# Building the first layer's up-weight sums from blocks already on the chip, and placing VectorE work in odd blocks

### What is the reference?

```python
# q, k, v: (8, 8, 576, 64); x: (4608, 512); w_gate, w_val: (512, 1536); w_out: (1536, 512)
def _attn_ref(q, k, v):                       # attention within chunks of 64 tokens
    scores = 1/sqrt(64) * q_c @ k_c.T         # per chunk and head
    attn = exp(scores - max(scores))
    attn = attn / (sum(attn) + 1e-09)
    return attn @ v_c
def _moe_ref(x, w_gate, w_val, w_out):
    g = x @ w_gate
    return (g / (1 + exp(-g)) * (x @ w_val)) @ w_out
def _moe2_ref(x, w_gate, w_val, w_out, rms_g):
    return _moe_ref(x / sqrt(mean(x * x) + 1e-06) * rms_g, w_gate, w_val, w_out)
def reference(...):                           # attention, layer 0, then layer 1
    return _moe2_ref(_moe_ref(attn_out), ...)
```

### What does the change do?

All 24 up sums of layer 0 (two halves of 12 steps) are now preps 0 to 23, made in the odd stage. They have no load: a new GpSimd function, `sum_odd_up`, computes both halves at once (four operations of 128 x 256) from `ow_raw`, the raw blocks that tile 0 loads for its own matmuls. The low parts of those blocks overwrite `ow_raw`, so `split_up_lo` now waits for the sums on both engines. All 12 down sums of layer 0, seven of which were preps of blocks 0 to 9 before, now load in or after the last odd step (preps 24 to 35). Layer 1's 72 preps come four to every two blocks in place of two to every block, at fixed steps: the VectorE low parts (steps 8 and 9 counted from an even block) fall in odd blocks. The low part of hidden block "22" goes from VectorE to GpSimd at step 4 of even blocks. The root-mean-square steps of layer 1's input get a table of places (`NORM_STEPS`) in place of two start offsets, with VectorE's parts in blocks whose f is odd. The loads of the first two down weights for the pair blocks come later.

```diff
-NORM_AT = (10, 37)
+NORM_STEPS = {
+    "square": (((1, 3), (1, 5), (2, 3), (2, 4), (2, 5), (3, 1), (3, 1)), ((6, 2), (6, 3), (6, 4), (6, 5), (6, 5), (7, 1), (7, 1))),
+    "high": (((3, 2),), ((7, 2),)), "low": (((3, 3),), ((7, 3),)), "sum": (((3, 5),), ((7, 5),)), "root": (((3, 6),), ((7, 6),)),
+    "invert": (((5, 1), (5, 2), (5, 2), (5, 3)), ((9, 0), (9, 1), (9, 2), (9, 2))),
+    "normalize": (((5, 4), (5, 5), (5, 6), (5, 6)), ((9, 3), (9, 4), (9, 5), (9, 5))),
+}
...
-H_LO_DVE = {"S1": 1, "S2": 2, "12": 3, "S4": 4, "22": 5}
-H_LO_POOL = {"11": 1, "S3": 2}
+H_LO_DVE = {"S1": 1, "S2": 2, "12": 3, "S4": 4}
+H_LO_POOL = {"11": 1, "S3": 2, "22": 3}
...
-PREP = [p for f in range(6) for p in up_sums(0, f)] + down_sums(0, 0, 1, 2, 3, 4)
-ODD_PREPS = len(PREP)
-PREP += up_sums(0, 6) + up_sums(0, 7) + down_sums(0, 5) + up_sums(0, 8) + down_sums(0, 6) + up_sums(0, 9) + down_sums(0, 7)
-PREP += up_sums(0, 10) + down_sums(0, 8) + up_sums(0, 11) + down_sums(0, 9, 10, 11)
+PREP = [p for f in range(FC) for p in up_sums(0, f)] + down_sums(0, *range(FC))
+FROM_ODD, ODD_LOADS = 2 * FC, (24, 25)
 for f_ in range(FC):
     for kind_, c_ in (("u", 0), ("u", 1), ("d", 0)):
         PREP += [(1, kind_, f_, c_, False), (1, kind_, f_, c_, True)]
-ODD_PREP_COUNTS = (2, 2, 1, 2, 1, 2, 1, 2, 1, 2, 1, 0)
-ODD_PREP_AT = [list(range(sum(ODD_PREP_COUNTS[:f]), sum(ODD_PREP_COUNTS[:f + 1]))) for f in range(FC)]
-PREP_AT = {n: tuple(range(ODD_PREPS + 2 * n, min(ODD_PREPS + 2 * n + 2, 36))) for n in range(10)}
-PREP_BLOCKS = [n for q, fs in ((1, range(1, 10)), (2, range(1, 10)), (3, range(10)), (4, range(8))) for n in (FC * q + f for f in fs)]
-PREP_AT.update({n: (36 + 2 * m, 36 + 2 * m + 1) for m, n in enumerate(PREP_BLOCKS)})
 PREP_RING = 4
-PREP_LOAD, PREP_SUM, PREP_HI, PREP_LO, PREP_STORE = (2, 2), (None, 8), (5, 10), (6, 11), (7, 12)
+PREP_PERIODS = [FC * q + f for q, fs in ((1, range(0, 10, 2)), (2, range(0, 10, 2)), (3, range(0, 10, 2)), (4, (2, 4, 6))) for f in fs]
+
+
+def prep_steps():
+
+
+
+    steps = {}
+    for k in range(FROM_ODD, len(PREP)):
+        if k in ODD_LOADS:
+            n, e = 0, k - ODD_LOADS[0]
+            at = (None, 1, 3, 4, 5)
+        elif k < 36:
+            n, e = divmod(k - ODD_LOADS[1] - 1, 2)
+            at = (2, 8, 10, 11, 12)
+        else:
+            (m, nth), e = divmod(k - 36, 4), 0
+            n = PREP_PERIODS[m]
+            at = ((1, None, 5, 8, 10), (1, 3, 6, 9, 11), (2, None, 6, 9, 11), (2, 4, 7, 10, 12))[nth]
+        steps[k] = [None if a is None else 7 * n + a + e for a in at]
+    return steps
+
+
+PREP_STEPS = prep_steps()
+PREP_LOAD, PREP_SUM, PREP_HI, PREP_LO, PREP_STORE = range(5)
 PREP_STORED = [16 * sum(1 + p[4] for p in PREP[k % PREP_RING:k + 1:PREP_RING]) for k in range(len(PREP))]
-PREP_SUMS = [4 * sum(p[4] for p in PREP[:k + 1]) for k in range(len(PREP))]
+PREP_LOADED = [16 * sum(j >= FROM_ODD for j in range(k % PREP_RING, k + 1, PREP_RING)) for k in range(len(PREP))]
+PREP_SUMS = [8 * (k // 2 + 1) if k < FROM_ODD else 4 * sum(p[4] for p in PREP[:k + 1]) for k in range(len(PREP))]
 
 
...
-
-            ks = []
-            for begin in (n - 2, n - 1, n):
-                for e, k in enumerate(PREP_AT.get(begin, ())):
-                    at = stage[PREP[k][4]]
-                    if at is not None and 7 * begin + at + e == 7 * n + i:
-                        ks.append(k)
-            return ks
+            return [k for k, steps in PREP_STEPS.items() if steps[stage] == 7 * n + i]
...
+                for k in (2 * f, 2 * f + 1):
+                    store_prep(k)
                 if f == FC - 1:
-                    load_down(DOWN_PAIRS)
-                for k in ODD_PREP_AT[f]:
-                    load_prep(k)
+                    for k in ODD_LOADS:
+                        load_prep(k)
                 if f + 1 < 2 * UNITS:
                     load_qk(UNITS + f + 1)
                     load_v(UNITS + f + 1)
-                if f:
-                    for k in ODD_PREP_AT[f - 1]:
...
                     if (n, i) == (0, 3):
-                        load_down(DOWN_PAIRS + 1)
                         store_odd(0)
-                    if i == 1 and n >= 3:
+                    if (n, i) == (1, 3):
+                        load_down(DOWN_PAIRS)
+                    if i == 1 and n >= 2:
...
@@ -820,6 +836,7 @@
             def split_up_lo(f):
                 slot = f % ODD_RING
                 dve.wait_ge(wu_hi, f + 1)
+                dve.wait_ge(prep_sums, PREP_SUMS[2 * f])
                 dve.tensor_tensor(ow[:, slot, 0, 1, :, :], ow_raw[:, slot, 0, 1, :, :], ow[:, slot, 0, 0, :, :].bitcast(fp32),
                                   ALU.subtract).then_inc(wu_lo_dve, 1)
 
...
                     divide(u - 1)
-            split_up_lo(0)
             for u in range(UNITS):
+                if u == 2:
+                    split_up_lo(0)
                 odd_x_low(u)
 
             for f in range(FC):
...
                     split_up_lo(f + 1)
-                if f:
-                    for k in ODD_PREP_AT[f - 1]:
-                        if k % 2 == 0:
-                            split_prep_lo(k)
+                if f == 0:
+                    split_prep_lo(0)
                 if f % 2 == 0:
                     split_down_lo(f // 2)
                 odd_product(0, f)
                 if f < 2 * UNITS:
                     divide(UNITS + f)
                 odd_low(0, f)
+                if f + 1 < FC:
+                    split_prep_lo(2 * f + 2)
                 for j in {10: (0,), 11: (2,)}.get(f, ()):
                     split_x_lo(0, j)
...
                         split_h_lo(g, "S4")
-                    if h_now and i == 6:
...
@@ -1193,6 +1210,8 @@
                 if (u, r) in ((2, 0), (1, 1)):
                     split_up_hi(r)
             split_down_hi(0)
+            for k in (0, 1):
+                split_prep_hi(k)
 
             for f in range(FC):
                 odd_act(0, f)
@@ -1203,8 +1222,9 @@
                 if 1 <= f <= 2 * UNITS:
                     turn(UNITS + f - 1)
                 odd_high(0, f)
-                for k in ODD_PREP_AT[f]:
-                    split_prep_hi(k)
+                if f + 1 < FC:
+                    for k in (2 * f + 2, 2 * f + 3):
+                        split_prep_hi(k)
                 if 1 <= f <= 2 * UNITS:
                     keep_x(UNITS + f - 1)
                 if f + 2 < FC:
...
@@ -1295,6 +1315,7 @@
             def split_up_lo(f):
                 slot = f % ODD_RING
                 pool.wait_ge(wu_hi, f + 1)
+                pool.wait_ge(prep_sums, PREP_SUMS[2 * f])
                 pool.tensor_tensor(ow[:, slot, 1, 1, :, :], ow_raw[:, slot, 1, 1, :, :], ow[:, slot, 1, 0, :, :].bitcast(fp32),
                                    ALU.subtract).then_inc(wu_lo_pool, 1)
 
@@ -1309,7 +1330,7 @@
                     return
                 at = lambda of: prep_buf(k)[2][:, BLOCK_AT[of], :]
                 done = PREP_SUMS[k] - 4
-                pool.wait_ge(prep_loaded[k % PREP_RING], 16 * (k // PREP_RING + 1))
+                pool.wait_ge(prep_loaded[k % PREP_RING], PREP_LOADED[k])
                 pool.tensor_tensor(at("11"), at("12"), at("11"), ALU.subtract).then_inc(prep_sums, 1)
                 pool.wait_ge(prep_sums, done + 1)
                 pool.tensor_tensor(at("12"), at("22"), at("12"), ALU.subtract).then_inc(prep_sums, 1)
@@ -1317,6 +1338,21 @@
                 pool.tensor_tensor(at("22"), at("22"), at("11"), ALU.subtract).then_inc(prep_sums, 1)
                 pool.wait_ge(prep_sums, done + 3)
                 pool.tensor_tensor(at("21"), at("21"), at("22"), ALU.subtract).then_inc(prep_sums, 1)
+
+            def sum_odd_up(f):
+                slot, b = f % ODD_RING, 2 * f % PREP_RING
+                of = lambda name: ow_raw[:, slot, :, 1, BLOCK_AT[name], :]
+                to = lambda name: prep_raw[:, b:b + 2, 1, BLOCK_AT[name], :]
+                pool.wait_ge(ow_loaded[slot], 16 * (f // ODD_RING + 1))
+                for k in (2 * f, 2 * f + 1):
+                    if k >= PREP_RING:
+                        pool.wait_ge(prep_stored[k % PREP_RING], PREP_STORED[k - PREP_RING])
+                pool.tensor_tensor(to("11"), of("12"), of("11"), ALU.subtract).then_inc(prep_sums, 2)
+                pool.tensor_tensor(to("12"), of("22"), of("12"), ALU.subtract).then_inc(prep_sums, 2)
+                pool.wait_ge(prep_sums, 8 * f + 2)
+                pool.tensor_tensor(to("22"), of("22"), to("11"), ALU.subtract).then_inc(prep_sums, 2)
+                pool.wait_ge(prep_sums, 8 * f + 6)
+                pool.tensor_tensor(to("21"), of("21"), to("22"), ALU.subtract).then_inc(prep_sums, 2)
 
             def split_prep_lo(k):
                 hi, lo, raw = prep_buf(k)
...
                 scale_probs(u)
-                if u == 1:
-                    split_up_lo(0)
+            sum_odd_up(0)
+            split_up_lo(0)
             split_down_lo(0)
+            sum_odd_up(1)
 
```

(55 more changed lines are left out.)

### What does the profiler show before the change?

One profiled execution on the slowest core, in us unless ns is written; L12 is line 12 of the kernel. 1 busy time (PEld: TensorE's weight loads), 2 busy tenths in 40 slices (PEclk: granted clock), 3 DMA queues, 4 the chain that ended last, 5 costly groups with the idle time before them and its releaser, 6 DMA issues.

```text
span 1772.2 us, 24330 instructions
## 1 busy us (share of the span) xinstructions
PE 1709.0 (96%) x8227; PEld 1376.9 (78%) x8227; DVE 1244.6 (70%) x1604; ACT 883.6 (50%) x1399; POOL 972.7 (55%) x826
## 2 busy tenths in 40 slices
PE   7898999999999999999999999999999999999999
PEld 6676778778877887777777777787878787888787
DVE  5445677777768767778787787877787777766711
ACT  5664566546665566545445534543444344433311
POOL 3447656754548444776768785755475547523200
PEclk9999999999999999999999999999999999999999
DMA  8999998689977999689887987575557556755662
GB/s 313 372 324 318 324 323 299 219 299 338 312 266 243 331 313 297 215 302 325 275 279 247 354 257 260 205 269 185 191 212 263 185 195 202 247 189 188 228 228 85
DMA packets 265179, 464.04 MB, mean 262 GB/s; under 512 B 14560, under 2 KB 125152, under 8 KB 263904
## 3 DMA queue, kind: packets, MB, share of 16 engines
q1 hardware_dynamic: 265056, 462.48, 76.3%
HBM read 368.05 MB, written 94.37 MB: 261 GB/s over the span
## 4 chain that ended last, share of the span: by engine, by line
PE 55%; DVE 13%; issue 7%; DMA 3%; POOL 1%; SPq 0%; ACT 0%; DVEq 0%
PE up_b L659 14%; PE up_e L659 9%; PE up_a L659 8%; PE dn_b L690 7%; PE dn_e L690 5%; PE dn_a L690 5%; DVE acc L901 3%; DVE h_lo L885 3%; DMA prep_raw<-wu_in 2%; PE up_e L700 2%; DVE h_sum L869 2%; PE up_a L700 2%; DVE xraw L916 1%; PE att L614 1%; PE att L595 1%
## 5 line engine op out<-in xcount | busy, mean ns | idle before, releaser
L659 PE MATMUL up_b<-x_hi,wu 128*128 128x512 f32 x1152 | 407.2, 394 | 3.1 <-DVE h_even L852 1.9
L659 PE MATMUL up_e<-x_hi,wu 128*128 128x512 f32 x768 | 271.1, 394 | 1.4 <-POOL x_lo L1350 1.4
L659 PE MATMUL up_a<-x_hi,wu 128*128 128x512 f32 x768 | 267.7, 389 | 2.4 <-DMA wu<-wu_kept 2.4
L659 PEld LDWEIGHTS up_b<-x_hi,wu 128*128 128x128 f32 x1152 | 216.7, 188 | 57.7 <-DVE h_even L852 4.9
L690 PE MATMUL dn_b<-h_hi,wd 128*128 128x512 f32 x576 | 225.7, 392 | 6.5 <-DVE h_lo L885 6.2
L901 DVE TENSOR_TENSOR acc<-dn_b,acc 128x512 f32<-128x512 f32 x256 | 175.4, 685 | 74.2 <-PE dn_b L690 73.5
L659 PE MATMUL up_b<-x_lo,wu 128*128 128x512 f32 x576 | 225.1, 391 | 0.0
L1374 POOL TENSOR_TENSOR h_lo<-h_even,h_hi 128x512 fp32r<-128x512 f32 x48 | 65.0, 1354 | 264.9 <-ACT h_hi L1147 264.9
L901 DVE TENSOR_TENSOR acc<-dn_e,acc 128x512 f32<-128x512 f32 x176 | 120.4, 684 | 120.9 <-PE dn_e L690 120.8
L1355 POOL TENSOR_TENSOR h_even<-gate,h_even 128x512 f32<-128x512 f32 x96 | 139.4, 1461 | 75.8 <-DVE h_even L857 61.1
L690 PE MATMUL dn_e<-h_hi,wd 128*128 128x512 f32 x384 | 152.5, 397 | 19.2 <-DVE h_lo L885 19.0
(11 more groups left out here) (192 smaller groups left out, 3673.7 us busy)
## 6 DMA issues: line engine op xcount, KB each, us to landing
wu<-wu_kept SPq DMA_DIRECT2D x96, 1024.0 KB, 6.1
wu<-wu_kept SPq DMA_DIRECT2D x96, 768.0 KB, 7.9
wd<-wd_kept SPq DMA_DIRECT2D x108, 512.0 KB, 5.4
wd<-wd_kept SPq DMA_DIRECT2D x96, 384.0 KB, 6.9
wu_kept<-prep SPq DMA_DIRECT2D x96, 256.0 KB, 2.9
prep_raw<-wu_in SPq DMA_DIRECT2D x72, 256.0 KB, 6.9
kp<-k_in SPq DMA_DIRECT2D x30, 512.0 KB, 6.2
wu_kept<-ow SPq DMA_DIRECT2D x12, 1024.0 KB, 6.3
```

The lines of the kernel that those rows point to most:

```text
L659: mm = pe.matmul(up_ps[BANK_OF[i]][:, :], wu[:, slot, c, wp, W_AT[i], :], (x_hi, x_lo)[xp][:, i, c, :], start=OPENS[i] and c == 0 and z == ...
```

### How long did it take before?

| | |
|---|---|
| time, median of 3 | 1,772.09 us (1,771.79 to 1,773.88) |
| the profiled execution: its own time, its span | 1,774.0 us, 1,772.2 us |
| TensorE matmul busy | 1,709.0 us (96%) |
| VectorE busy | 1,244.6 us (70%) |
| ScalarE busy | 883.6 us (50%) |
| GpSimd busy | 972.7 us (55%) |
| DMA queue 1: bytes, share of 16 engines | 462.48 MB, 76.3% |
| `prep_raw` loads of `wu_in` | x72, 256.0 KB each, median 6.9 us to landing |
| VectorE `h_lo<-h_sum,h_hi` | x144, mean 1,130 ns |
| GpSimd busy, TensorE busy in 0 to 44 us | 14.54 us, 33.61 us |
| TensorE busy, DMA share in 44 to 88, 88 to 132, 132 to 176, 176 to 220 us | 39.04, 40.47, 36.43, 41.64 us; 1.03, 0.93, 0.89, 0.93 |

### What was predicted before the run?

The prediction took TensorE to bound the kernel, with 63.2 us idle. From 1,772 us it took 12 us for the odd stage and 13 us for the pair blocks: 1,747 us, range 1,735 to 1,764.

### Did it help?

Run time stayed within half a per cent, down by 0.45%.

The changed kernel takes 1,765.56 us (median of 5 runs, 1,762.44 to 1,767.13) against 1,772.09 us: a ratio of 0.9955, 95% interval 0.9944 to 0.9967. It is 6.5 us faster, where 25 us had been forecast. The profiled execution took 1,765.56 us with a span of 1,763.8 us.

A forecast was written before the change was run, and what follows sets the result against it.

The forecast's parts named there:

- That TensorE bounds the kernel and only its idle time can be won: Whole kernel: TensorE is busy 1,709.0 of 1,772.2 us, so the change can only win idle time, 63.2 us, or add to it.
- The odd stage, 12 us forecast: Odd stage: 14.4 us of TensorE waits nearly vanish, the key load's 4.9 us shrinks, less some costs; 12 us won.
- Half of VectorE's 25.2 us of low-part waits, 13 us forecast: Pair blocks: half of TensorE's 19.0 + 6.2 us waits for VectorE's low parts of hidden sums goes, 13 us won.
- They cost GpSimd 48 x 1.6 us = 77 us, which it has in idle time: Pair blocks: 48 low parts leave VectorE and take 77 us of GpSimd's idle time.
- The strongest way to the other side: Even blocks: GpSimd's products come late, TensorE waits 2 us more in some 20 of 48, 40 us lost, 1,787 us; slower 0.08.
- The sum of 1,747 us: Whole kernel: 1,772 less 12 us in the odd stage and 13 us in the pair blocks gives 1,747 us.

### Why the forecast of 25 us came out as 6.5

The main cause: in the pair blocks the change puts GpSimd's sums of a weight two steps (about 4 us) behind the place where the load that they read is issued, where six steps lay between before. The loads take 7 us to land (median), so GpSimd stood in its list 20 times, 64.2 us together, and what lay behind it (row squares, the low part of hidden block 22) reached TensorE late. Between block 38 and block 60 that cost 11.4 us, 5.0 of them idle and 6.4 at a lowered clock. With only those loads issued one or two steps earlier the kernel took 1,754.1 us, and with only the sums moved two steps later 1,749.6 us. With the part of the change in the odd stage alone it took 1,765.5 us, so everything that was done to the pair blocks, forecast at 13 us, gave nothing on balance, and the odd stage, forecast at 12 us, gave 7.4 us.

- **That TensorE bounds the kernel and only its idle time can be won**: right, but incomplete. A wait can also cost what runs at the lower clock behind it. The idle time grew 5.0 us in the bad stretch, the loss was 11.4 us.
- **The odd stage, 12 us forecast from 14.4 us of waits that go and a key wait that shrinks**: the named waits for ScalarE and GpSimd (8.5 and 5.9 us) did vanish, but TensorE's idle time up to block 0 fell by only 2.8 us. The key loads' waits grew from 5.8 to 12.7 us. The largest of them, 6.8 us, comes from the prep stores that the change puts ahead of the key load in SyncE's in-order list: the store waits 9.7 us for a low part, and with the key load ahead of it that bank's waits fell to 1.0 us. The rest of the 8.8 us by which the changed kernel led at block 0, 6.0 us, is busy time at a higher clock (0.96 against 0.93), which the forecast did not have. The odd-stage part alone measured 7.4 us. In its profile 2.7 us of that stood at block 12 and 4.2 us came between blocks 12 and 16, where it lacks a single wait of 2.9 us of the kernel before and the slow stretch behind it; so the 7.4 us support the named mechanism only in part.
- **Half of VectorE's 25.2 us of low-part waits, 13 us forecast**: taken by itself this term held. The waits fell by 14.4 us, to 10.8; with the odd-stage part alone 21.9 us of them were left, so 11.1 us of the fall belong to the edits in the pair blocks. At block 38 the changed kernel led by 18.0 us, where the odd-stage part alone led by 6.2.
- **"They cost GpSimd 48 x 1.6 us = 77 us, which it has in idle time"**: this is the step that failed. As an amount it is true: the 48 low parts took GpSimd 63.9 us, and it was busy 996 us of 1,764. But an engine with idle time is not free at the step where it is needed. The forecast left out the waits that the new places would bring: 64.2 us of GpSimd waiting for loads, and behind it 10.7 + 5.0 us of new waits of TensorE. The diff itself moved the sums from step 9 (load at step 3) to steps 3 and 4 (loads at 1 and 2), and the profile's 6.9 us to landing for these loads stood beside the 2.04 us that a step takes at best (six up matmuls in 1.36 us and three down matmuls in 0.68 us, by the chain of waits before); comparing those two would have shown it. The forecast priced work and left out where it stands in its list.
- **The strongest way to the other side** named GpSimd's even blocks as too full, with TensorE waiting 2 us more in some 20 of them, 40 us lost. The place was right, the reason wrong, and TensorE's new waits were seven, 15.7 us together. The extra low part and the eight sums stay in the kernel that took 1,749.6 us, with the same GpSimd busy time in that stretch (236.5 against 235.4 us).
- **The sum of 1,747 us** was reached within 3 us once the sums stood two steps later: 1,749.6 us. The forecast described the change without this flaw. That it came so close is in part luck: its two terms of 12 and 13 us measured 7.4 us and about 15 us (1,765.5 less 1,749.6 us, with the ratios 0.9960 and 0.9876 to the kernel before).
- Moving TensorE's row squares five steps later made it worse, 1,770.4 us: TensorE's 10.7 us of waits for them became 13.6 us of waits for VectorE, which holds a step of the same chain in its own list.

The Trainium skill ("DMA: Bandwidth & Descriptors", section "Rules for kernel authors") advises to issue a transfer early and wait for it late; the runs agree, with 64.2 us of GpSimd waits at two steps' distance and 15.5 us with the earlier issue. The same page's section "Anatomy of one DMA — SWDGE (gpsimd) path" gives about 2.0 us plus the bytes at 436 GB/s for one transfer on GpSimd's path, from which an estimate for 256 KB is 2.6 us; here, issued from SyncE among other transfers (DMA share 0.76 from block 38 to block 60), the median was 7.1 us, and the measurement decides.

### What carries over to other kernels?

When a change moves a load and its consumer to new places in fixed lists, compare the distance in time between the two with the measured time to landing, on the busiest stretch, before pricing anything else. Count the distance from where the load is really issued: here a load placed in step 1 went out in step 3, behind one that waited for a buffer. An in-order engine with half its time idle can still be the one that stops the kernel: ask what stands behind the instruction that waits, on that engine and on each engine with a step of the same chain. The same holds for a queue that only issues transfers: a store that waits for a result keeps every load behind it back.

### What did the runs show of the hardware?

- Four waits of TensorE between blocks 38 and 60 of the changed kernel (3.76, 3.98, 2.58 and 3.90 us) each stood beside a stretch at the lower clock: after the first, which ended at 797.7 us, the granted clock was 0.51 from 798 to 803 us. A wait of 2.75 us that ended at 193.1 us was not followed by one (1.00 in the next 6.9 us). Over this stretch of the changed kernel the extra busy time of TensorE (6.4 us) was more than the extra idle time (5.0 us).
- Four other profiles with the same instruction lists up to block 0 had block 0 at 163.4, 164.1, 164.4 and 164.4 us, against 161.6 us in the changed kernel's own. The first 165 us, with a DMA share of 0.95 in the changed kernel and the clock falling at different places, vary by 2.8 us from run to run, and at block 12 the leads of the same five profiles differ by 4.1 us. A lead read from one profile there is good to 3 or 4 us.
- 256 KB weight loads had a median of 7.1 us (`wu_in`) and 7.4 us (`wd_in`) from issue to landing and a longest of 10.6 us in the changed kernel.
- The same VectorE instruction got faster where other work was moved: 144 low parts of hidden sums (128x512) took 1,130 ns on average in the kernel before, 1,140 ns with the odd-stage part alone, and 935 ns in the changed kernel. That is 28 us less VectorE time, beside the 48 low parts that left it. Which of the moves in the pair blocks does it wasn't separated.
